# A routed two-stage MoE kernel: expert rows turned in 32x32 blocks on the vector engine instead of on TensorE, loads in feature groups, a fourth up-projection accumulator

**Profiler page.** How to read it: one execution, slowest core, us unless ns; L and a number is a source line. 1 busy time by engine, 2 the same in 40 slices (tenths; PEclk the granted TensorE clock), 3 DMA queues, 4 the chain that set the end, 5 groups by cost and what they waited for, 6 DMA issues and landing times.

```text
span 1036.1 us, 15623 instructions
## 1 busy us (share of the span) xinstructions
PE 1011.0 (98%) x6268; PEld 930.5 (90%) x6268; DVE 353.7 (34%) x916; ACT 335.8 (32%) x572; POOL 179.0 (17%) x162
## 2 busy tenths in 40 slices
PE   6999999999999999999999999999999999999995
PEld 5888989989989989989998889898998989898994
DVE  4454431411421420410415455334252534334320
ACT  1322332422511511521524343334242424333320
POOL 3665330200100110010010410111101020111102
PEclk9999999999999999999999999999999999999998
DMA  9976389410010020020062435472707153442403
GB/s 292 352 239 224 144 251 310 146 48 0 35 57 0 23 68 0 10 81 1 1 242 94 116 88 175 132 215 70 195 14 200 53 154 111 134 132 42 113 11 41
DMA packets 57162, 119.51 MB, mean 115 GB/s; under 512 B 8528, under 2 KB 17104, under 8 KB 56976
## 3 DMA queue, kind: packets, MB, share of 16 engines
q1 hardware_dynamic: 42240, 79.23, 22.9%
q0 software_dynamic: 12560, 35.55, 14.4%
q10 hardware_dynamic: 2304, 3.93, 1.0%
HBM read 89.78 MB, written 41.59 MB: 127 GB/s over the span
## 4 chain that ended last, share of the span: by engine, by line
PE 93%; DMA 2%; SPq 2%; DVE 1%; issue 1%; ACT 0%; POOLq 0%; ACTq 0%
PE bank L495 28%; PE bank L497 28%; PE bank L496 28%; PE bank L695 2%; PE bank L507 1%; PE bank L573 1%; PE bank L552 1%; PE bank L543 1%; DMA w_raw<-w 1%; DMA qk_in<-kT 1%; PE bank L565 1%; PE bank L528 1%; DMA result<-y_out,idx 0%; PE bank L545 0%; SPq L357 0%
## 5 line engine op out<-in xcount | busy, mean ns | idle before, releaser
L495 PE MATMUL bank<-x_hi,w_sb 128*128 128x384 f32 x576 | 195.4, 339 | 0.2 <-DVE x_lo L1026 0.2
L497 PE MATMUL bank<-x_hi,w_sb 128*128 128x384 f32 x576 | 192.8, 335 | 0.0
L496 PE MATMUL bank<-x_lo,w_sb 128*128 128x384 f32 x576 | 192.6, 334 | 0.0
L1453 POOL DMA_INDIRECT result<-y_out,idx x40 | 62.3, 1557 | 386.3 <-ACT y_out L936 288.1
L1026 DVE TENSOR_TENSOR h_raw<-bank,sig 128x384 f32<-128x384 f32 x64 | 35.7, 558 | 241.2 <-PE bank L497 238.0
L495 PEld LDWEIGHTS bank<-x_hi,w_sb 128*128 128x128 f32 x576 | 108.2, 188 | 1.2 <-issue 0.3
L496 PEld LDWEIGHTS bank<-x_lo,w_sb 128*128 128x128 f32 x576 | 108.2, 188 | 0.2
L497 PEld LDWEIGHTS bank<-x_hi,w_sb 128*128 128x128 f32 x576 | 108.1, 188 | 0.0
L1437 POOL DMA_INDIRECT rows_scratch<-yt,slot_i x36 | 38.6, 1072 | 397.6 <-DVE slot_i L1134 388.5
L495 PE MATMUL bank<-wo_hi,h_hi 128*128 128x512 f32 x216 | 86.7, 401 | 0.0
L495 PE MATMUL bank<-xa_hi,w_hi 128*128 128x384 f32 x256 | 86.0, 336 | 0.0
(11 more groups left out here) (156 smaller groups left out, 1747.2 us busy)
## 6 DMA issues: line engine op xcount, KB each, us to landing
w_in<-w SPq DMA_DIRECT2D x16, 1024.0 KB, 7.0
w_raw<-w SPq DMA_DIRECT2D x32, 512.0 KB, 8.9
rows_scratch<-pads POOLq DMA_DIRECT2D x8, 1290.0 KB, 25.5
row_in<-rows_scratch SPq DMA_DIRECT2D x40, 258.0 KB
result<-zeros POOLq DMA_DIRECT2D x1, 4864.0 KB, 51.2
qk_in<-qT SPq DMA_DIRECT2D x16, 288.0 KB, 3.6
qk_in<-kT SPq DMA_DIRECT2D x16, 288.0 KB, 5.0
kv_in<-kn SPq DMA_DIRECT2D x16, 256.0 KB, 4.7
```

The costliest lines, as they stand in the source:

```text
L495: pe.matmul(o, a_hi, b_hi, start=first, stop=False)
L496: pe.matmul(o, a_hi, b_lo, start=False, stop=False)
L497: return pe.matmul(o, a_lo, b_hi, start=False, stop=last)
L1453: pool.indirect_dma_start(out, bass.IndirectOffsetOnAxis(ap=idx[:, n:n + 1], axis=0), y_out[n % 3][:, :], None, compute_op=ALU.add,).then_ ...
```

**Old kernel.**

- three runs: 1038.54, 1040.56, 1041.88 us, median 1040.56
- the profiled execution: 1037.9 us, its span 1036.1 us
- PE busy: 1011.0 us, 98%
- DVE, ACT, POOL busy: 353.7, 335.8, 179.0 us
- granted TensorE clock: 0.996 of full speed
- last product ends: about 1025 us

**Computes.**

```python
def _attn_ref(q, k, v):                       # 4 batches, 8 heads, 576 tokens, head size 64
    scores = scale * np.matmul(q, k.transpose(0, 1, 3, 2))
    ret = scores * Dmat[None]                 # causal, gamma ** distance
    return np.matmul(ret, v)

def _moe_ref(x, w_gate, w_val, w_out):        # 2304 tokens, 512 -> 1536 -> 512
    gate = 1.0 / (1.0 + np.exp(-(x @ w_gate)))
    return gate * (x @ w_val) @ w_out

def _moe2_ref(x, w_gate, w_noise, noise, w1, w2):   # 8 experts, 512 -> 1024 -> 512, two per token
    noisy_logits = x @ w_gate + np.log1p(np.exp(x @ w_noise)) * noise
    top2, top2_w = two largest, softmax over the two
    for e in range(E):
        for k in range(2):
            mask = top2[:, k] == e
            h = np.maximum(x[mask] @ w1[e], 0.0)
            out[mask] += top2_w[mask, k, None] * (h @ w2[e])
```

**Patch.** The PE transposes are removed. The rows of a half are loaded by four transfers, one for each group of 128 features: group b lands on partitions 32b to 32b+31, with token 32a+i on partition 32b+i and its 128 features side by side, in runs of 512 bytes. A fifth transfer brings the four extra numbers of each row. One DVE instruction for each tile (`turn`) then transposes 32x32 blocks within `xa_in` into `xa_turned`. After it partition 32b+j holds feature 128b+32k+j. To match this order, w1's rows are loaded by four transfers too, each to 32 partitions, in place of two to 128. ACT and DVE now split from `xa_turned` in SBUF rather than from PSUM. Bank 0, which is free now, becomes the fourth accumulator of `up`. Two buffers for each half let the loads run an expert ahead. The down-projections of tiles 0 and 3 wait for each hidden block as they come to it, not for all eight, and tile 2 of expert 0 is no longer cut in three pieces. `y_out` and other tiles move to other addresses.

```diff
-        row_in = [c.place(f"row_in{i}", [P, ROW]) for i in range(3)]
+        xa_in = [c.place("xa_in0", [P, HA // Q, P])]
+        xa_turned = c.place("xa_turned", [P, HA // Q, P])
+        meta_in = [c.place(f"meta_in{i}", [P, TE, ROW - D]) for i in range(2)]
+        HID = (bank[1], bank[2], bank[3], bank[0])
             def load_w1(e):
-                for k in range(2):
-                    sp.dma_start(w1_in[:, 2 * k:2 * k + 2, :],
-                                 w1[e, 2 * P * k:2 * P * (k + 1), :].rearrange("(k p) f -> p k f", p=P)
-                                 ).then_inc(w1_dma[k], 16)
+                for b in range(P // Q):
+                    sp.dma_start(w1_in[Q * b:Q * b + Q, :, :],
+                                 w1[e, P * b:P * b + P, :].rearrange("(k j) f -> j k f", j=Q)).then_inc(w1_dma, 16)
+            def load_half(e, part):
+                if e >= 2:
+                    sp.wait_ge(xt_ready, TE * (e - 2) + HALF_TILES[part][1])
+                    sp.wait_ge(meta_ready, TE * (e - 2) + HALF_TILES[part][1])
+                first, end = HALF_TILES[part]
+                at, n = e * REGION + P * first, P * (end - first)
+                x, landed = ((xa_in, xa_dma), (xb_in, xb_dma))[part]
+                for b in range(P // Q):
+                    sp.dma_start(x[e % 2][Q * b:Q * b + Q, :, :],
+                                 rows[at:at + n, P * b:P * b + P].rearrange("(a i) d -> i a d", i=Q)
+                                 ).then_inc(landed[e % 2], 16)
+                sp.dma_start(meta_in[e % 2][:, first:end, :],
+                             rows[at:at + n, D:ROW].rearrange("(t p) m -> p t m", p=P)).then_inc(landed[e % 2], 16)
...
-                for k in range(KB):
-                    mm = pe.transpose(XT[:, P * k:P * k + P], row_in[n % 3][:, P * k:P * k + P], ident)
-                mm.then_inc(xt_ready, 1)
-                    if n >= 3:
-                        pe.wait_ge(ht_lo_ready, n - 2)
+                    if n >= 4:
+                        pe.wait_ge(ht_lo_ready, n - 3)
-                pe.wait_ge(ht_lo_ready, 2 * EB * e + (EB if t < 3 else 2 * EB))
+                for k in range(EB):
+                    if t in (0, 3):
+                        pe.wait_ge(ht_lo_ready, 2 * EB * e + (0 if t < 3 else EB) + k + 1)
...
                 y_copy(c, 0)
+                if last:
+                    act.wait_ge(val_ready, FB * NCH)
+                    for t in range(3):
+                        xt_round(0, t)
                 yT_copy(c, 0)
...
-                act.copy(hi[:, :, o:o + P], bank[0][:, :].rearrange("p (k t) -> p k t", t=P)).then_inc(xt_hi_ready, 1)
+                act.copy(by_token(hi[:, :, o:o + P]), by_feature(turned(t))).then_inc(xt_hi_ready, 1)
...
+            def turn(e, t):
+                x, landed, first = (xa_in, xa_dma, 0) if t < 3 else (xb_in, xb_dma, 3)
+                a = 4 * (t - first)
+                dve.wait_ge(landed[e % 2], 16 * HALF_DMAS * (e // 2 + 1))
+                if e:
+                    dve.wait_ge(xt_lo_ready, TE * (e - 1) + t + 1)
+                dve.transpose(turned(t).rearrange("p a d -> p (a d)"),
+                              x[e % 2][:, a:a + 4, :].rearrange("p a d -> p (a d)")).then_inc(xt_ready, 1)
...
+                        if e + 1 < E and part and 2 <= f < 2 + TE:
+                            turn(e + 1, f - 2)
```

More of the change, by code:

```diff
@@ L32 @@
 ROW = D + 4
-META_TOK, META_W1, META_W2, META_E1 = D, D + 1, D + 2, D + 3
+META_TOK, META_W1, META_W2, META_E1 = range(D, ROW)
+Q = 32
 TE = 5
@@ L185, in program @@
         c = Region(160 * KIB, 36 * KIB)
+        xa_in.append(c.place("xa_in1", [P, HA // Q, P]))
+        xb_in = [c.place(f"xb_in{i}", [P, HB // Q, P]) for i in range(2)]
+        xb_turned = c.place("xb_turned", [P, HB // Q, P])
+        y_out = [c.place(f"y_out{i}", [P, D]) for i in range(3)]
         iota = c.place("iota", [P, TAB])
@@ L440, in _ @@
                 sp.wait_ge(scattered[i], 16 * (NCH - 1))
-            for t in range(3):
-                load_rows(0, t)
+            load_half(0, 0)
             load_w2(0)
@@ L461, in _ @@
                     load_w1(e + 2)
-                    for t in range(3):
-                        load_rows(e + 2, t)
+                    load_half(e + 2, 0)
                 if e + 1 < E:
@@ L637, in mlp, with output @@
                         positions(prev)
-                output(c, turn_first)
-            def output(c, turn_first=False, first=False):
+                output(c, last=last)
+            def output(c, last=False, first=False):
                 for j in range(TJ):
@@ L714, in up, with down @@
                     mm.then_inc(hid_ready, 1)
-            def down(e, t, halfway=None, ks=range(EB)):
+            def down(e, t):
                 n = TE * e + t
@@ L773, in _ @@
                 for t in range(TE):
-                    down(e, t, (lambda: turn_x(e + 1, t)) if e + 1 < E else None)
+                    down(e, t)
             n_over = over_count(pe)
@@ L1244, in _ @@
             dve.wait_ge(room_step, 2)
+            for t in range(3):
+                turn(0, t)
+            for t in range(3):
+                xt_rest(0, t)
+                meta(0, t)
             for k in range(KB):
                 w1_rest(0, k)
-            for t in range(2):
-                xt_rest(0, t)
-                meta(0, t)
-            xt_rest(0, 2)
-            meta(0, 2)
             at = [0]
@@ L1266, in _ @@
             for t in range(3, TE):
+                turn(0, t)
+            for t in range(3, TE):
                 xt_rest(0, t)
                 meta(0, t)
+            turn(1, 0)
             for f in range(EB):
                 relu_rest(0, 1, f)
-                if f in (3, 5, 7):
-                    xt_rest(1, (f - 3) // 2)
-                    meta(1, (f - 3) // 2)
+                if f in (2, 4, 6):
+                    xt_rest(1, f // 2 - 1)
+                    meta(1, f // 2 - 1)
+                if f in (0, 3, 5, 7):
+                    turn(1, (1, 2, 3, 4)[(0, 3, 5, 7).index(f)])
             for k in range(KB):
```

149 lines of the change are left out of this document (64 added, 85 removed).

**Outcome.** Faster: a run takes 1.1% less time than it did.

The changed kernel takes 1026.94 us (median of 4 executions, 1026.16 to 1030.38) against 1039.55 us for the kernel before (4 executions), a ratio of 0.989 [0.988, 0.991]. The prediction was 1031 us, between 1018.5 and 1036. The profiled execution took 1027.7 us with a span of 1025.9 us, 10.2 us less than the 1036.1 us before; the prediction for it was 7.9 us less. One execution of the kernel before, taken beside the first experiments, took 5733 us and is left out of every ratio.

A forecast was written before the change was run, and what follows sets the result against it. PE, busy 98% of the span, was taken as the bound. Transposes (18.6 us) and waits (2.1) gave 20.7 us, less stalls of 5.1 and 7.7: 7.9 gained, 1030.0 to 1032.7, so 1031 us, range 1018.5 to 1036.

The forecast's parts named there:

- What the removed transposes are worth: PE's expert stage: each of 40 turns taken from PE saves 0.465 us, 18.6 us in all.
- The three waits: PE's expert-stage waits before the first down-projection, for bank 0 and for an accumulator: all 2.1 us gained.
- The turn on DVE, 0.69 us hidden: DVE between half b blocks: a turn takes 0.69 us, like a same-size split, and fits the 1.01 us free.
- 205 GB/s for 32 partitions: Load queue: 32-partition transfers run at 205 GB/s, between 103 and 410, so w1 lasts 10.2 us instead of 5.1.
- The rival of a quarter of the rate: Loads at 103 GB/s, w2 late for experts 2 to 6 too: 1079 us; chance 0.07, shared with a slow turn.
- the full rate: Rival: 32-partition transfers run at 410 GB/s, gain 18.1 us, 1021 us; chance 0.25.
- 512-byte packets at 45 ns: Row loads: 45 ns per 512-byte packet makes half a take 5.0 us, the first expert's rows landing at 547.9.
- Packets dearer: Rival: a 512-byte packet costs 90 ns, both stalls grow by 5.8 us, 1039 us; chance 0.10.
- First expert, 5.1 us: Last dense chunk: PE's logits stall 5.1 us for the yT copy, behind three row splits on ACT.
- Second expert, 7.7 us: Expert 1's up-projection: w2's first part lands 17.5 us after the start, so PE stalls 6.5 and 1.2 us.
- The sum: Whole kernel: 20.7 gained less stalls of 5.1 and 7.7 leaves 7.9 us gained; 1031 us predicted.
- The fourth accumulator, 0.2 us by itself: Up-projection: one more block of 2.08 us before PE must wait, worth 0.2 us of the gross gain by itself.

The follow-up runs named there:

- the first experiment: Changed kernel with w1 loaded to all 128 partitions in two transfers, the turn reading with a stride of four; 1020.19 us, ratio 0.982 to the kernel before.
- The reordering: Changed kernel with ACT's list at the last dense chunk reordered, the first two output copies ahead of the three row splits; 1020.70 us, ratio 0.982 to the kernel before.

**Why the prediction held, and where its steps were off.**

**What the removed transposes are worth: right.** 40 x 0.465 = 18.6 us were worked out; from expert to expert it is 19.0, and by the busy time 19.2. The three waits gave 2.8 us instead of 2.1, since the list of waits counts a little less than the distance from start to start.

**The turn on DVE, 0.69 us hidden: right**, 0.70 us, and none of the 35 turns of experts 1 to 7 is waited for. The split of the same size was the right neighbour. The step has a condition that the first experiment found: with a strided read the same turn takes 1.12 us.

**205 GB/s for 32 partitions: right**, 196 to 229 in the windows from 534 to 542 us, and four experiments put w1's rate down to which partitions a transfer reaches. The working itself only took the middle of two bounds that lie four times apart, so that it hit this well is partly luck. The rival of a quarter of the rate falls, as does the full rate.

**512-byte packets at 45 ns: right in what it gave.** The rows landed at 548.2 where 547.9 was worked out. "Packets dearer" would have meant some 554. Queue q1 from 632 to 635 us after, while the rows of expert 2 load:

```profile
q1 hardware_dynamic: 1400, 0.65, 122.6%
```

That is 42 ns for a packet, the small ones included, but the share is above 100%, so packets overlap on an engine. The rows came through at 213 to 218 GB/s there and 210 to 224 from 542 to 546 us, the rate of w1: whether the packets or the 32 partitions hold them there isn't shown, since no run loaded rows in 512-byte runs to 128 partitions. One step of the working doesn't follow from its rows: 1.8 us from issue to landing less 1.1 us ahead of the flow leave 0.7 us for the landing, not 1.0.

**First expert, 5.1 us: right**, 5.06 in the list of waits and 5.2 from start to start. The second part of its rows was hidden, as worked out.

**What is missing: the clock.** The prediction took a wait of PE at its length; what the wait does to the clock behind it was put at nothing, without a reason. The wait for `yT` cost 5.1 us and then 3.3 us more at half clock. The reordering shows the two go together: without the wait there is no half clock, and once the attention's 1.5 us are taken out the time fell by the sum of both.

**Second expert, 7.7 us: the mechanism was right, the size was not;** it was 3.06. The failed term is the landing of w2's first part, 17.5 us after the start, which was 12.8. From there on the step holds: 12.8 + 3.64 - 14.6 = 1.8 us, and the first wait was 1.77. The 17.5 was 8.3 + 1.0 + 5.1 + 3.1. The base is 8.5 and not 8.3 if it is counted from PE's start, and the 1.0 was 0.7 (w1 is issued 4.6 us ahead of the start, 5.3 before). The 5.1 for w1 measured 2.8 in the old kernel with narrow w1, and 2.5 from the other side (w2's part comes 10.3 us after the start with wide w1, 630.65 less 620.32, instead of 12.8). That leaves 12.8 - 8.5 - 0.7 - 2.5 = 1.1 us for the rows, not 3.1. The reason for w1 is in the queues. Before, POOL's stores of the result took 35.3% of the engines' time from 622 to 626 us, beside w1:

```profile
q1 hardware_dynamic: 265, 0.99, 69.5%
q0 software_dynamic: 132, 0.26, 35.3%
```

and the rate of both together fell to between 281 and 309 GB/s from 623 to 626. w1 therefore didn't need 5.1 us there but the time from 618.7 to about 626, when 2.13 MB had passed, 7.3 us. The same from 626 to 632 us after:

```profile
q1 hardware_dynamic: 955, 1.26, 83.0%
q0 software_dynamic: 144, 0.26, 23.8%
```

1.52 MB in 6 us are 253 GB/s: with the narrow w1 and rows the stores came on top of some 210 GB/s, not at their cost. At 205 GB/s w1 takes 10.2 us, 2.9 more than these 7.3 and not 5.1 more: the step added a difference taken where nothing slowed w1 to a base where the stores did. I read this from the queues; no run without the stores was made. For the rows there is a second reading. Without them w2 comes 3.7 us earlier, and 0.79 MB at 410 GB/s would have been 1.9 us of this before, which leaves 1.8 us. Between 1.1 and 1.8, where 3.1 was forecast; why so little isn't shown.

**The sum.** 7.9 forecast; 4.4 less lost at expert 1 (3.3 for 7.7), 0.7 more from the old waits, 0.4 more from the turns, less 0.1 at `yT` and 3.3 for the clock: 10.0 of the 10.2 measured. Two misses of opposite sign, 4.4 and 3.3 us, let the time come out 4 us from the forecast; that part is luck. The 1079 us of the quarter rate are its sum from the median alone; from where the forecast itself starts, 1031 + 7.9, they would be 1077.

**The fourth accumulator, 0.2 us by itself:** in the changed kernel it is worth 2.7 us by the profiled executions, 2.4 of it at expert 1 (61.05 us without it, 58.67 with it), because the change had made w2 late there.

**What to carry to other kernels.**

Count a transfer by the partitions that it reaches and not by its bytes alone: to 32 or 64 neighbouring ones it ran at half the rate here. And put the loads that are needed first ahead of it in the queue; with ACT's order mended, that won as much here as widening the load. Look behind every hand-over that an in-order engine makes for the bottleneck: three splits placed one copy too early cost 8.4 us, nearly half of what the whole change saved in products. When a transfer is made slower, take its old duration from the place in question: a difference worked out where the queue was undisturbed was too much where other stores had already slowed it.

**What the runs showed of the hardware.**

- PE's granted clock fell to 0.50 (1.2 GHz) with a wait at the last dense chunk, whether PE stood 5.1, 2.3 or 1.65 us. At expert 1 it fell with 3.8 us (three accumulators) and with 3.0 us (64 partitions), and didn't with 1.77 and 0.97 us (the changed kernel) or 2.3 and 0.4 us (w1 to 32 partitions, profiled execution). At the dense chunk the logits, with 16 columns for each 128 of weights, followed the wait; whether that matters wasn't tried. The length of the wait alone doesn't decide it: 2.3 us did it in one place and not in the other. Nor does it set the cost. From the logits to expert 0 PE needed 3.2 us more at half clock with the waits of 5.1 and 1.65 us, and 1.6 us more with that of 2.3 (15.15, 15.14 and 13.53 us, against 11.97 without a wait).
- Of the five executions of the old kernel with narrow w1, three had a mean clock of 0.991 to 0.993 and took 1044.0 to 1044.5 us, two 0.996 and 0.997 and 1041.4 to 1041.9 us. The profiled one is of the latter. Whether the wait at expert 1 cost the clock in the others isn't shown: the ten executions of the plain kernel beside them range as widely (0.992 to 0.997, 1037.4 to 1041.1 us), and the clock can fall elsewhere, as in the first 40 us (0.96 in the profiled execution of the changed kernel, 1.00 in that of the kernel before).
- A 32x32-block transpose of 128x512 fp32 on DVE took 0.70 us, like an elementwise operation of that size, and 1.12 us with a read stride of four elements.
- SP needed 5.34 us to issue the four row transfers at 532.54, and 6.66 us for w2 behind them, where the old kernel's four w2 transfers took 2.32 us at the same place. Small packets aren't needed for this: in the old kernel with w1 to 32 partitions w2's four took 5.15 us. At expert 1 it made SP issue w2 at 628.66, 3.8 us after the last down-projection was read, but the engines were at a share of 0.97 or more from 622 to 637 us, so no transfer is seen to have started late by it.
